# First two slots of the first expert layer cut out of expert 0's first 256 rows, slot 0's first product inside attention's last steps, and a shorter slot plan

**Trace summary.** One profiled execution on the slowest core, in us unless ns is written; L12 is line 12 of the kernel. 1 busy time (PEld: TensorE's weight loads), 2 busy tenths in 40 slices (PEclk: granted clock), 3 DMA queues, 4 the chain that ended last, 5 costly groups with the idle time before them and its releaser, 6 DMA issues. The chain is left out here.

```text
span 860.6 us, 18195 instructions
## 1 busy us (share of the span) xinstructions
PE 823.0 (96%) x6380; PEld 604.7 (70%) x6381; DVE 433.6 (50%) x1268; ACT 319.3 (37%) x809; POOL 123.2 (14%) x148
## 2 busy tenths in 40 slices
PE   8999999979999999999999993899999999999996
PEld 7888888767887778887788862855555565656653
DVE  8899999743333333333333336655736455463000
ACT  4878788714433444334443340011111212112120
POOL 5123433320000000000000000102111020211201
PEclk9999999969999999999999995799999999999998
DMA  9455555746557565566464420424415042345100
GB/s 319 149 173 193 184 180 177 271 144 249 176 193 255 172 217 173 190 219 246 175 218 151 180 101 1 144 69 165 156 47 184 22 181 92 120 160 198 38 19 29
DMA packets 61920, 136.23 MB, mean 158 GB/s; under 512 B 4696, under 2 KB 36320, under 8 KB 61856
## 3 DMA queue, kind: packets, MB, share of 16 engines
q1 hardware_dynamic: 45824, 98.87, 32.6%
q0 software_dynamic: 6912, 23.75, 8.1%
q10 hardware_dynamic: 9120, 12.77, 4.6%
HBM read 117.48 MB, written 17.89 MB: 157 GB/s over the span
## 5 line engine op out<-in xcount | busy, mean ns | idle before, releaser
L1382 PE MATMUL p_o<-w2s,hid_t 128*128 (+1 forms) x432 | 156.8, 498 | 0.7 <-ACT hid_t L1218 0.7
L1366 PEld LDWEIGHTS p_h<-x_t,w1s 128*128 128x128 f32 x1296 | 150.9, 192 | 8.0 <-issue 1.1
L1366 PE MATMUL p_h<-x_t,w1s 128*128 128x128 f32 x1296 | 153.4, 275 | 0.8 <-issue 0.8
L1829 PE MATMUL p_gh<-g_t,w1s 128*128 128x384 f32 x384 | 135.1, 496 | 0.0
L1845 PE MATMUL p_go<-w2s,g_hid 128*128 128x384 f32 x384 | 134.0, 492 | 0.0
L1382 PEld LDWEIGHTS p_o<-w2s,hid_t 128*128 128x128 f32 x432 | 75.7, 190 | 42.1 <-issue 6.0
L1218 ACT ACTIVATE hid_t<-p_h 128x512 f32<-128x512 f32 x54 | 32.1, 597 | 187.8 <-PE p_h L1366 180.8
L1829 PEld LDWEIGHTS p_gh<-g_t,w1s 128*128 128x128 f32 x384 | 69.7, 190 | 42.0 <-issue 2.7
L1845 PEld LDWEIGHTS p_go<-w2s,g_hid 128*128 128x128 f32 x384 | 69.6, 190 | 40.1
L1587 ACT ACTIVATE g_hid<-p_gh 128x384 f32<-128x384 f32 x64 | 31.4, 491 | 120.2 <-PE p_gh L1829 120.2
L1548 POOL DMA_INDIRECT g_in<-y_rows,table x24 | 24.1, 1004 | 257.7 <-DVE table L1702 252.8
(11 more groups left out here) (267 smaller groups left out, 1165.0 us busy)
## 6 DMA issues: line engine op xcount, KB each, us to landing
w1s<-in_w SPq DMA_DIRECT2D x28, 1536.0 KB, 6.5
kr_t<-in_kr_t SPq DMA_DIRECT2D x24, 512.0 KB, 4.0
w1s<-in_w1b SPq DMA_DIRECT2D x8, 1536.0 KB, 6.6
w2s<-in_w2b SPq DMA_DIRECT2D x8, 1536.0 KB, 10.2
w2s<-in_w POOLq DMA_DIRECT2D x12, 768.0 KB, 6.7
w_pad<-in_w_t SPq DMA_DIRECT2D x24, 256.0 KB, 3.1
v_pad<-in_v_pad SPq DMA_DIRECT2D x24, 256.0 KB, 4.2
x_in<-sorted_rows ACTq DMA_DIRECT2D x28, 198.0 KB, 2.5
```

What stands on the lines that cost most here:

```text
L1366: ins = pe.matmul(p_h[g][:, m, :], w1s[:, q, a, f:f + P], x_t[:, q, a, :], start=(a == 0), stop=(a == KD - 1))
L1382: ins = pe.matmul(p_o[:, :], hid_t[:, m, :], w2s[:, bass.ds(half, 1), m, :].rearrange("p o n -> p (o n)"), start=(m == 0), stop=(m == KF - 1))
L1829: ins = pe.matmul(p_h[n % 3][:, :], w1s[:, p % 2, a, m * P:(m + 1) * P], x_t[:, a, :], start=(a == 0), stop=(a == KD - 1))
```

**Starting point.**

| | us |
|---|---|
| median of three runs | 871.31 (869.63 to 873.97) |
| the profiled execution, its own time | 862.33 |
| its span | 860.6 |
| PE busy | 823.0 |
| DVE busy | 433.6 |
| ACT busy | 319.3 |
| POOL busy | 123.2 |
| mean granted TensorE clock | 0.972 of full |

**Computes.**

```
attention: r, k, v, w of shape (4, 8, 768, 48), u of shape (8, 48)
    y[t]   = r[t] @ (state + (u * k[t]) outer v[t])
    state  = w[t] * state + k[t] outer v[t]          # per batch and head
x = y as (3072 tokens, 384)
first expert layer: 8 experts, w1 (384 x 1024), w2 (1024 x 384)
    e(token)   = argmax of cosine(x, expert_emb) / tau
    out[token] = gate(token) * (relu(x @ w1[e]) @ w2[e])
second expert layer: the same sizes, but each expert takes at most
    3072 / 8 = 384 tokens, in the order of falling logits x @ w_gate
    out[token] = relu(x @ w1[e]) @ w2[e]
```

**Modification.**

- Slots 0 and 1 no longer come out of the plan. They are rows 0 to 127 and 128 to 255 of expert 0's region, fixed beforehand. SP fetches slot 0's rows once the first 18 chunks are stored and slot 1's once the first 21 are (`AHEAD_FROM`), both in attention's block. The 256 rows are set to zero at the start by one more transfer.
- If expert 0 has fewer than 128 rows by chunk 18, or fewer than 256 by chunk 21 (`short`), the plan is shifted by two slots, both slots are done again, and the first results are overwritten (`plan_redo`, `place`).
- Slot 0's rows are turned by PE just after attention's last `x_back`, copied by ACT, and slot 0's eight blocks of x @ w1 are laid among the last steps of attention: one, one, two and four blocks. They use PSUM tiles of attention (`p_kb`, `p_g`). Their ReLU is in attention's block too. PE's 8 + 8 unread products go.
- SP loads w1 of expert 0 twice, into both buffers, ahead of the w2 loads.
- `plan_slots` has 7 steps in place of 9 and runs at the end of attention's block; `plan_rows` has 5 in place of 12 and runs in the first layer's block after the copy of slot 1's rows. Expert 0's padding moves from attention's end to the first layer's block, where SP has six.
- The flag `bad` is written ahead of the last `place`, and POOL loads it ahead of its last scatter.
- `loop` writes slots 0, 1 and 2 out. In later slots the place of tokens, logits and outputs is the slot's number less a register (0 or 2).

```diff
+AHEAD = 2
+PLANNED = SLOTS + AHEAD + 1
+AHEAD_FROM = 6 * G, 7 * G
...
-SLOT_STEPS, ROW_STEPS = 9, 12
+SLOT_STEPS, ROW_STEPS = 7, 5
...
+def plan_redo(dve, keep, s_p, made):
+    short, redone, shift, redo_rows = (keep[n] for n in ("short", "redone", "shift", "redo_rows"))
+    chain = chained(dve, s_p, made)
+    chain(dve.tensor_tensor(redone[:, :], short[:, 0:1], short[:, 1:2], ALU.max))
+    chain(dve.tensor_scalar(redo_rows[:, :], redone[:, :], -float(AHEAD * P), None, ALU.mult))
+    chain(dve.tensor_scalar(redone[:, :], redone[:, :], float(AHEAD), None, ALU.mult))
+    dve.tensor_copy(shift[:, :], redone[:, :]).then_inc(s_p, 1)
...                                                   # attention, SP
-            load_w1(sp, io["w1"], 0, keep["w1s"][:, 0, :, :], keep["s_slot"][0])
+            for q in range(AHEAD):
+                load_w1(sp, io["w1"], 0, w1s[:, q, :, :], keep["s_slot"][q])
...
-            sp.wait_ge(s_plan, 1)
-            pad_regions(sp, range(1), io, keep, s_first_pad)
+            for q in range(AHEAD):
+                rows_stored(sp, s_sc, AHEAD_FROM[q])
+                sp.dma_start(x_in[:, q, :], sorted_rows[q * P:(q + 1) * P, :]).then_inc(first["xin"][q], 16)
...                                                   # attention, POOL
+                if t - G - 3 == NT - 1:
+                    bad_w = flag(pool)
                 if t >= G + 3:
                     scatter(t - G - 3)
...                                                   # attention, ACT
+                if t == NT:
+                    x0_evac()
                 if t >= 1:
                     x_evac(t - 1)
...
+            for g in range(2):
+                relu(g)
             judged(act, "scalar")
...                                                   # attention, DVE
                     judge()
+                    dve.wait_ge(s_redo, AHEAD)
+                    plan_redo(dve, keep, s_redo, AHEAD)
...
+                    if j == LAST and t == job[-1] + 2:
+                        dve.wait_ge(s_narrow, 3)
+                        dve.tensor_scalar(bad[:, :], p_d[:, 0, 0:1], float(P), None, ALU.is_lt).then_inc(s_narrow, 1)
...
+            plan_ends(dve, keep, s_ends_known)
+            dve.wait_ge(s_redo, AHEAD + 4)
+            plan_slots(dve, keep, s_plan)
             judged(dve, "vector")
...                                                   # attention, PE
+            x0_transposes()
+            x_forward(NT - 1)
+            first_h(range(0, 1))
+            counts(LAST - 1)
+            first_h(range(1, 2))
+            logits(NT - 1)
             pe.wait_ge(s_narrow, 2)
             pe.wait_ge(s_diag, NT)
             pe.matmul(p_d[:, 0, 0:1], ones[:, :], narrow[:, NT:NT + 1], start=True, stop=True).then_inc(s_narrow, 1)
-            keep_busy(pe, 8, p_y[:, 0, :], ones)
+            first_h(range(2, 4))
+            counts(LAST)
+            first_h(range(4, KF))
             judged(pe, "tensor")
...                                                   # first layer, ACT
+                if is_slot(i, 1):
+                    act.wait_ge(s_plan, SLOT_STEPS + ROW_STEPS)
+                    act.wait_ge(s_pads, 16 * E)
+                if not is_slot(i, 0):
+                    load_x(i + 1, 1 - q, turn if q == 0 else turn + 1)
...
-            rows_stored(act, keep["s_sc"], keep["s_first_pad"])
-            act.dma_start(x_in[:, 0, :], io["sorted_rows"][0:P, :]).then_inc(s_xin[0], 16)
+            norm(0, 0, 0)
+            shifted = act.value_load(shift[0:1, 0:1], min_val=0, max_val=AHEAD)
+            rows_stored(act, keep["s_sc"])
             pad_regions(act, range(E - 2, E), io, keep, s_pads)
-            norm(0, 0, 0)
-            act.wait_ge(s_plan, SLOT_STEPS + ROW_STEPS)
-            act.wait_ge(s_pads, 16 * (E - 1))
...                                                   # first layer, DVE
             def body(i, q, turn):
+                if is_slot(i, 0):
+                    x_evac(1, 1)
+                    plan_rows(dve, keep, s_plan)
                 scale(i, q)
...                                                   # first layer, PE
+                first = is_slot(i, 0)
+                if first:
+                    x_transposes(1, 1, 0)
+                else:
+                    pe.wait_ge(s_slot[q], 16 * (turn + 1))
+                    pe.wait_ge(s_xtev, i + 1 + CREDIT)
+                for g in range(0 if first else 2):
...
-            keep_busy(pe, 8, p_h[1][:, 0, :], ident)
-            used = slots_used(pe)
             pe.wait_ge(s_wg, 16)
-            x_transposes(0, 0, 0)
```

More of the change, by code:

```diff
@@ L127, in plan_ends @@
     chained(dve, s_p, 0)(dve.tensor_copy(keep["pad_row"][:, :], keep["base"][:, :]))
-SLOT_STEPS, ROW_STEPS = 9, 12
+SLOT_STEPS, ROW_STEPS = 7, 5
 def plan_slots(dve, keep, s_p):
-    base, region, ones, steps, iota_s = (keep[n] for n in ("base", "region", "ones", "steps", "iota_s"))
-    slot_expert, last_slot, count, over = (keep[n] for n in ("slot_expert", "last_slot", "count", "over"))
+    base, ones, steps, iota_s, redone = (keep[n] for n in ("base", "ones", "steps", "iota_s", "redone"))
+    slot_expert, last_slot, over = (keep[n] for n in ("slot_expert", "last_slot", "over"))
@@ L199, in attention @@
     u_blk = sb("u_blk", [P, PR, 32], F32)
-    first = sb("first", [P, PR, P + 2], F32)
+    start = sb("start", [P, PR, P + 2], F32)
     last = sb("last", [P, PR, P + 2], F32)
@@ L578, in scan_after @@
                 dve.wait_ge(s_after, t + 1)
-                dve.reciprocal(first[:, :, 0], after[:, t % 2, :, 1]).then_inc(s_inv, 1)
+                dve.reciprocal(start[:, :, 0], after[:, t % 2, :, 1]).then_inc(s_inv, 1)
             def scan_before(t):
@@ L585, in scan_before @@
                     dve.wait_ge(s_rdec, t - 1)
[L586 removed]
+                dve.tensor_tensor_scan(flat(before[:, t % 2, :, :]), flat(w_pad[:, q, :, :]), flat(start[:, :, :]),
                                        0.0, ALU.mult, ALU.add).then_inc(s_before, 1)
@@ L831, in _, with x0_transposes, first_h @@
             pe.wait_ge(s_shape, 2)
-            for t in range(-1, NT + 3):
+            def x0_transposes():
+                pe.wait_ge(first["xin"][0], 16 + CREDIT)
+                pe.wait_ge(s_kback, updates_before(NT))
+                for a in range(KD):
+                    ins = pe.transpose(p_kb[:, a, :], x_in[:, 0, a * P:(a + 1) * P], ident[:, :])
+                ins.then_inc(first["xt"], 1)
+            def first_h(blocks):
+                for m in blocks:
+                    if m == 0:
+                        pe.wait_ge(keep["s_slot"][0], 16)
+                        pe.wait_ge(first["xtev"], 1 + CREDIT)
+                        pe.wait_ge(s_masked, 2 * NT)
+                    for a in range(KD):
+                        ins = pe.matmul(p_g[m // PR][:, m % PR, :], w1s[:, 0, a, m * P:(m + 1) * P], x_t[:, 0, a, :],
+                                        start=(a == 0), stop=(a == KD - 1))
+                    if m % PR == PR - 1:
+                        ins.then_inc(first["h"], 1)
+            for t in range(-1, NT):
                 if t + 1 < NT:
@@ L1074, in on_vector @@
             step(dve.tensor_copy(pos[:, :], pos_f[:, :]))
-        plan_ends(dve, keep, s_plan)
+        dve.memset(keep["short"][:, :], 1.0).then_inc(s_pad, 1)
+        dve.memset(keep["x_in"][:, :, :], 1.0).then_inc(s_pad, 1)
+        dve.memset(keep["hid_t"][:, :, :], 0.0).then_inc(s_pad, 1)
+        dve.wait_ge(s_pad, 5 + CREDIT)
+        plan_redo(dve, keep, s_plan, 0)
+        dve.wait_ge(s_plan, 4)
+        plan_ends(dve, keep, s_again)
+        plan_slots(dve, keep, s_slots)
     def on_tensor(pe):
@@ L1350, in body @@
             def body(i, q, turn):
-                first = isinstance(i, int)
-                if first:
+                if isinstance(i, int) and i < AHEAD:
                     expert, half = 0, 0
@@ L1356, in body @@
                     half = pe.snap(expert % 2)
-                pe.wait_ge(s_slot[q], 16 * (turn + 1))
-                pe.wait_ge(s_xtev, i + 1 + CREDIT)
-                for g in range(2):
-                    if g == 1 and not first:
+                first = is_slot(i, 0)
[5 more added lines that the diff above has]
+                for g in range(0 if first else 2):
+                    if g == 1:
                         y_transposes(i - 1, 1 - q)
```

225 lines of the change are left out of this document (110 added, 115 removed).

**Effect.** New time over old: 0.9924, so faster.

The changed kernel takes 864.04 us (median of 5 runs, 862.86 to 865.93) where the kernel before, run beside it, takes 870.76 (5 runs, 868.05 to 873.97): ratio 0.9924, 95% interval 0.9895 to 0.9954. The forecast was 862.6 in a range of 858.9 to 868.0.

A forecast was written before the change was run, and what follows sets the result against it. PE, busy 96% of the span, was taken as the bound. Removed 11.66 less 0.7 (block's start) and 2.2 (clock) gives 8.76, so 8.7: 862.33 becomes 853.6, and the median 871.31 becomes 862.6, range 858.9 to 868.0.

The forecast's parts named there:

- Removed, 11.66: First layer's block: 5.36 us of unread products, register load and transposes, and 6.30 of slot 0's first product with ReLU, go.
- The block's start, +0.7: End of attention's block: later logits copy, last scatter and POOL's drain move the next block's start from 186.03 to 186.7.
- The tail's clock: Attention's tail: with more PE work the clock stays at 1.0 to 184; slot 0's first block starts near 176.5.
- the prediction's high bound: Block's start at 188.6 if the tail's clock is low and the last four blocks take 5.7 in place of 2.84.
- The new block's clock, 2.2: First layer's block: PE's 2.5 us idle gap lets the clock fall to 1.2 GHz, costing 2.2 us; bounds 0 and 5.6.
- rival 1: The clock holds over the gap at the block's end: gain 10.96 us, time 860.4; chance 0.17.
- Slot 0's rows on SP: Attention: rows queued behind the w2 loads land at 173.0 to 174.7, wanted at 174.8; cost 0, at most 1 us.
- Rival 3: Slot 0's rows come very late and hold PE's tail; landing at 187 gives +3.5, 874.8 or more; chance 0.05.
- The new block's other work: First layer's block: scaling, padding, ReLU and slot 2's w1 cost nothing; without cover at most 1 us each.
- The clears at the start, "0, at most 0.3": Kernel start: clearing transfers larger by 0.8 MB, while loads are issued well before use, cost 0, at most 0.3 us.
- Rival 2: A wait replaces the gain: low clock in the tail, or late slot 0 rows, padding or w1; 866.1; chance 0.18.
- Rivals 3 and 4: Slot 0's rows very late, 874.8 or more, chance 0.05; the two slots done again, 886, chance 0.02.

The follow-up runs named there:

- b_clears: The kernel before with the changed kernel's larger clearing transfers of y_rows and sorted_rows, issued by ACT at the start; 871.2 us, ratio 1.0015.
- a_sp_none_ahead: a_spclear with none of slot 0's blocks ahead of the last logits, blocks 0 to 3 together behind the p_diag product; 864.97 us, ratio 0.9946.
- a_again: The changed kernel once more, unchanged, on one chip with a repeat of a_sp_0_1_27; 864.24 us, ratio 0.9923.
- a_spclear: The changed kernel with the 256-row clear of sorted_rows issued by SP at chunk 3 instead of by ACT at the start; 863.07 us, ratio 0.9908.
- a_sp_again: a_spclear once more, unchanged, on the chip of a_sp_0_1_27; 863.12 us, ratio 0.9929.
- a_sp_warm: a_spclear with nine unread products behind block 7, in PE's wait for the end of the block; 863.5 us, ratio 0.9908.
- a_sp_0_1_27: a_spclear with block 0 ahead of the last counts but one, block 1 behind the p_diag product, blocks 2 to 7 behind the last counts; 859.69 us, ratio 0.9898.
- b_again: The kernel before, unchanged, profiled once more; 871.23 us.

**Why the prediction came out right, step by step.**

**The sum.** Forecast 8.76 for the handover, measured 8.00 (29.09 to 21.09), and 8.2 with the second executions (29.53 to 21.32). The whole: 870.76 to 864.04, 6.7, so 2.0 less than 8.7; 0.8 of it is the handover, and 1.3, by b_clears' middle value, would be the clears. Two terms of the handover were off in opposite directions, one by 1.7 and one by 0.9. That the sum came this near is in part luck.

**Removed, 11.66.** Right: the unread products, the register load and slot 0's first product with its ReLU are gone from the block, and nothing was done again. Between slots 11.95 as before.

**The block's start, +0.7, was the mis-sized step.** From `x_back` to the block's first product it was 11.86 and is 14.24 (178.54 to 192.78): +2.38. The prediction put the copy of the last logits 0.5 later, 5.7 behind `x_back`, and let `plan_redo` set it; it came 7.2 behind. `plan_redo` was over at 184.03, and the copy waited till 185.76 for the products. From there the chain runs as worked out: POOL's drain ends 188.71 + 3.65 = 192.36, 2.7 behind the scatter's end of 189.67, the step that the prediction took from the earlier trace rows. DVE's drain ends at 192.3 too, so both arrivals compete, as in the forecast. The table shows which edit makes the copy of the logits late: in all six executions with block 1 between the counts and the logits it is 1.39 to 3.58 late, and in the four orders without it DVE did not wait. It is no general rule of place: `slot_of`, which waits for the last counts, is 0.03 to 1.95 late in orders with one to four blocks ahead of them (in a_sp_none_ahead, with four, 0.04). Nor is it particular to small products. ACT's ReLU of blocks 0 to 3, which waits for block 3 alone, starts 2.0 behind block 3's recorded end in the changed kernel (187.32 against 185.31), and in a_again, a_spclear, a_sp_again and a_sp_warm too. PE's own records show nothing of it. Whether the products run later than recorded or only their signals are late was not told apart, and why stays open.

The Trainium skill ("Perfetto Trace Analysis", section "Tensor Engine Instruction (MATMUL, LD_WEIGHTS)") says that a product's recorded end is an estimate and that its semaphore moves only once PSUM has acknowledged the writes. The rows agree as far as they go: the copy is 0.03 behind the logits' recorded end in the kernel before and up to 3.58 behind it in the changed one. So an end in PE's timeline is to be held against the consumer's start.

**The tail's clock.** Right in the execution shown: 1.00 from 180 to 192, block 0 2.2 behind `x_back` where 2.3 was forecast (176.5 - 174.2). In a_again it was low under the last four blocks, as in the prediction's high bound. The block's end lay near that bound's price in the execution shown too, for another reason, the late copy.

**The new block's clock, 2.2.** From the first product to slot 1 it was to be 5.57 + 2.2 = 7.8, and is 6.85: 0.9 less than forecast. The place was right in this execution: PE idle for 2.80 us, then 0.52 and 0.62 in two windows. The cause, the gap at the block's end, is not shown: a_sp_again idled 3.72 us there at full clock, and in a_again, a_spclear and five others the clock fell in the tail instead. The clock came back after 3.4 us, not after the 4.6 read from the earlier trace rows; those 4.6 were the end of a low stretch of 13.7 that began near 177. The prediction also worked out 2.3 and then took 2.2. a_sp_again is the control: the product with w2 takes 5.33 at full clock, so the low one costs 1.0 there and about 0.3 in the transposes ahead (0.66 against 0.36 from their start to the product's). That is rival 1's price here, not 2.2.

**Slot 0's rows on SP.** Right. SP's timeline after:

```profile
154.43 7.63 SPq L364 DMA_DIRECT2D w2s<-in_w  x2
174.32 11.84 SPq L371 DMA_DIRECT2D x_in<-sorted_rows  x2
```

The first of the two x_in loads lands 2.4 later, at 176.7, and PE turns the rows at 179.01; in a_sp_0_1_27 it is 171.26 + 2.3 for 175.92. The margin is 2.3 both times. The first w2 load, 18.9 us from issue to landing, is in at 173.3, and the DMA share falls to 0.05 from 174 to 175, so the ring's order that the prediction feared was not put to the test. What held the rows' issue was chunk 17's scatter, which the prediction took to be in by then: it starts at 168.58 and lands 5.7 later, and the issue follows at 174.32. Rival 3 did not come about.

**The new block's other work.** Right: `y_row` waits 0.26 for PE, slot 2 starts 11.95 behind slot 1, so neither padding nor ReLU nor w1 is felt.

**The clears at the start, "0, at most 0.3", failed in place and size.** They were judged by the bandwidth of the loads. What they take is ACT's queue: 0.46 us for the first transfer's issue and 2.14 for the second's. b_clears prices them at +1.3 us (-0.1 to +2.7 by its interval), a_spclear gives back 1.0, so the size is a likely reading and the later start of ACT is what is shown. That the last `x_back` is 4.4 later than in the execution shown before is only in part theirs: both executions of the changed kernel have 6.8 us of low clock near the start, but so has a_sp_warm, with the clear on SP and `x_back` at 178.26. Whether ACT's longer issue makes that stretch likelier stays open.

**Rivals.** Rival 2, a wait in place of the removed one, is what half happened: a new wait of 1.7 us, at a place it didn't name. Its 866.1 did not come: the padding and slot 0's rows were on time, and the clock cost 0.9 less. Rivals 3 and 4 did not occur.

**What to carry to other kernels.**

Work put into an engine's waits must be placed by the signals around it: a block of six products right ahead of the logits delayed their copy by 1.4 to 3.6 us here. Moving it freed that copy and put part of the wait at the next signal, 1.9 us at the last counts, so look at every consumer behind the moved work. A large transfer is priced on its issuer's queue as well as by bytes. Compare stages, not whole executions, when one kernel's executions differ as much as the change is worth.

**What the runs showed of the hardware.**

- **One kernel's time follows its mean granted clock.** Seven runs of the changed kernel on one chip: 861.8 (0.980), 861.8 (0.978), 862.8 (0.976), 864.2 (0.974), 865.6 (0.972), 866.6 (0.970), 868.8 (0.968). That is 0.58 us for each 0.001, over the whole spread. The mean hides where the clock is low: from the last `y_row` transpose of the first layer to the second layer's first `p_gh` product the low stretch lasted 30.7 us in a_again and 23.9 in a_sp_0_1_27, and that part of the kernel took 41.8 and 41.2. Low stretches of 3.4 us come and go at the same few places, the start, the handover and the second layer, from one execution to the next.
- **At equal mean clock the two kernels lie about 3 us apart.** Runs of the kernel before at 0.972 average 868.3 (7 runs), at 0.970 869.7 (8). The changed one has 865.6 at 0.972 and 865.9 and 866.6 at 0.970, about 3 less. The rest of the 6.7 goes with less time at 1.2 GHz: the removed work lay under a low clock that begins in the earlier trace rows at 177 and lasted 13.7 us there (10.2 in b_again and b_clears), and a handover of the changed kernel has 3.4. Runs picked by their clock come from several chips and put their low stretches in different places, so this split is a reading and not a measurement.
- **A drain behind an indirect scatter** ended 2.7 us after the scatter's end in the kernel before, the changed one and a_sp_0_1_27 (185.33 + 3.73 = 189.06, scatter's end 186.36), though the drain itself was recorded as 2.33, 3.65 and 3.73 us.
